# An expert network behind a two-dimensional Fourier transform: rows stored as two fp16 halves and loaded by DMA transpose in both expert layers

### Which function is being tuned?

```python
X = np.fft.fft(x, axis=1)
X = np.fft.fft(X, axis=2)
x = X.real.astype(np.float32).reshape(B * S, D)
# layer 1; layer 2 is the same, with logits of normalised rows against expert_emb, over tau
logits = x @ w_gate
expert_idx = np.argmax(logits, axis=1)
probs = softmax(logits)
for e in range(E):
    mask = expert_idx == e
    h = np.maximum(x[mask] @ w1[e], 0.0)
    out[mask] = probs[mask, e, None] * (h @ w2[e])
```

### What does the change do?

The Fourier part stores each row as two fp16 halves: ScalarE writes the high half into the row buffer, and VectorE the low half (`rows_low`), before GpSimd may send the rows. The pitch of these rows grows from 258 to 264 fp32 words, 1056 bytes. The first layer then loads a block transposed by the DMA, as the second already does, and `turn`, both `x_part` and their PSUM tile are gone. The input of the Fourier part comes as two arrays, direct and mirrored columns; from batch 1 on the sum of the two is made by an accumulating load that GpSimd issues, and of the sixteen fold sums that VectorE did per batch eight remain. In the first layer ScalarE copies the down product from PSUM to a tile `raw` (`rows_raw`), and squares, maxima, high and low halves are taken from that copy. The splitting of the first layer's weights on VectorE is cut in four pieces. GpSimd's loop over batches is unrolled. Unchanged lines of the diff are cut.

```diff
+    direct = x[:, rows, 1:P + 1].transpose(0, 3, 1, 2, 4, 5)
+    mirror = x[:, rows[:, ::-1], D - 1:P - 1:-1].transpose(0, 3, 1, 2, 4, 5)
     d = 1 + np.arange(P)
     edge = np.stack([x[:, 0, d], x[:, N // 2, d], x[:, 0, (D - d) % D], x[:, N // 2, (D - d) % D]])
     return {
-        "x_fold": np.ascontiguousarray(fold).reshape(B, 2, P, 2 * NC * D),
+        "x_direct": np.ascontiguousarray(direct).reshape(B, P, 2, 2 * NC * P),
+        "x_mirror": np.ascontiguousarray(mirror).reshape(B, P, 2, 2 * NC * P),
...
+            def first_x(h):
+                for i, t in enumerate(("x_direct", "x_mirror")):
+                    sp.dma_start(xin[:, i, h], a[t][0, :, h]).then_inc(sm[f"x_first{h}"], 16)
+            def load_x(b):
+                if b > 1:
+                    sp.wait_ge(sm["fold"], FOLDS * (b - 2) + 2)
+                else:
+                    for h in range(2):
+                        sp.wait_ge(*x_summed(0, h))
...
+            def sum_x(b):
+                pool.wait_ge(*x_here(b))
+                nc.gpsimd.dma_start(xin[:, b % 2], a["x_mirror"][b], accum_op=ALU.add, max_dma_last_dim=4 * 2 * NC * P).then_inc(sm[f"x_sum{b % 2}"], 16)
...
                 for c in range(NT):
-                    wait_alone(pool, sm["pool_passed"], sm["row_built"], ROWSTEP * b + c // 4 + 1 + 2 * c + 2)
+                    if c == NT // 2 and b + 4 < B:
+                        sum_x(b + 4)
+                    wait_alone(pool, sm["pool_passed"], sm["row_low"], NT * b + c + 1)
...
                     scale = sAB[:, par, 0, c:c + 1]
-                    s.activation(rowbuf[:, at_:at_ + 2, 0:P], ab[:, par, c, :, 0:P], ACT.Identity,
+                    s.activation(rowparts[:, at_:at_ + 2, 0:P], ab[:, par, c, :, 0:P], ACT.Identity,
                                  scale=scale).then_inc(sm["row_built"], 1)
-                    s.activation(rowbuf[:, at_:at_ + 2, P:D], ab[:, par, c, ::-1, P:0:-1], ACT.Identity,
+                    s.activation(rowparts[:, at_:at_ + 2, P:D], ab[:, par, c, ::-1, P:0:-1], ACT.Identity,
                                  scale=scale).then_inc(sm["row_built"], 1)
...
+                j = i - 2
+                if i < 2:
+                    dve.wait_ge(*x_summed(b, i))
+                    if b:
+                        dve.wait_ge(sm["fold"], FOLDS * b)
+                    for q in range(2):
+                        last = v.tensor_tensor(sides[:, q, i], xin[:, b % 2, i, 0:NC * P], xin[:, b % 2, i, NC * P:],
+                                               ALU.subtract if q else ALU.add)
                 else:
-                    j = i - 6
-                    dve.wait_ge(sm["fold"], 8 * b + 6)
+                    dve.wait_ge(sm["fold"], FOLDS * b + 2)
                     for q in range(2):
-                        last = v.tensor_tensor(folds[:, 2 * j + q].rearrange("p c d -> p (c d)"), sides[:, q, 0, 0],
-                                               sides[:, q, 1, 0], ALU.subtract if j else ALU.add)
-                    last.then_inc(sm["fold"], 1)
+                        last = v.tensor_tensor(folds[:, 2 * j + q].rearrange("p c d -> p (c d)"), sides[:, q, 0],
+                                               sides[:, q, 1], ALU.subtract if j else ALU.add)
+                last.then_inc(sm["fold"], 1)
+            def first_sum(h):
+                dve.wait_ge(sm[f"x_first{h}"], 32)
+                for s in range(2):
+                    part_ = slice(s * NC * P, (s + 1) * NC * P)
+                    last = v.tensor_tensor(xin[:, 0, h, part_], xin[:, 0, h, part_], xin[:, 1, h, part_], ALU.add)
+                last.then_inc(sm[f"x_sum_first{h}"], 1)
...
+            def pieces(q):
+                n = w_cols[q] // 4
+                return [slice(j * n, (j + 1) * n) for j in range(4)]
             def weight_high(i):
                 dve.wait_ge(sm["w_scale"], i + 1)
                 dve.wait_ge(sm["w_sumsq"], 2 * i + 2)
                 place_free(dve, i)
-                v.tensor_scalar(part(i, 0)[:, 0, :], staged(i)[0][:, 0:w_cols[0]], wsc[:, i % 2, 1, 0:1], None,
-                                ALU.mult).then_inc(sm["w_hi0"], 1)
+                for piece in pieces(0):
+                    last = v.tensor_scalar(part(i, 0)[:, 0, piece], staged(i)[0][:, piece], wsc[:, i % 2, 1, 0:1], None, ALU.mult)
+                last.then_inc(sm["w_hi0"], 1)
             def weight_low(i, q):
                 dve.wait_ge(sm[f"w_hi{q}"], i + 1)
-                v.scalar_tensor_tensor(part(i, q)[:, 1, :], staged(i)[q][:, 0:w_cols[q]], wsc[:, i % 2, 1, q:q + 1],
-                                       part(i, q)[:, 0, :], ALU.mult, ALU.subtract).then_inc(sm["w_lo"], 1)
+                for piece in pieces(q):
+                    last = v.scalar_tensor_tensor(part(i, q)[:, 1, piece], staged(i)[q][:, piece], wsc[:, i % 2, 1, q:q + 1],
+                                                  part(i, q)[:, 0, piece], ALU.mult, ALU.subtract)
+                last.then_inc(sm["w_lo"], 1)
...
+            def rows_low(b, par, c0, c1):
+                for c in range(c0, c1):
+                    at_ = 2 * slot(par, c)
+                    dve.wait_ge(sm["row_built"], ROWSTEP * b + c // 4 + 1 + 2 * c + 2)
+                    for j, src in ((0, ab[:, par, c, :, 0:P]), (1, ab[:, par, c, ::-1, P:0:-1])):
+                        last = v.scalar_tensor_tensor(rowparts[:, at_:at_ + 2, D + j * P:D + (j + 1) * P], src,
+                                                      sAB[:, par, 0, c:c + 1], rowparts[:, at_:at_ + 2, j * P:(j + 1) * P],
+                                                      ALU.mult, ALU.subtract)
+                    last.then_inc(sm["row_low"], 1)
...
-                    for i in range(4):
-                        ahead(i)
+                    ahead(0)
+                    ahead(1)
+                    if b >= 2:
+                        rows_low(b - 2, par, 2, 5)
                     spectrum(b, 0)
                     if b >= 2:
                         ext_columns(b - 2)
-                    ahead(4)
-                    ahead(5)
+                        rows_low(b - 2, par, 5, 8)
                     largest(b - 1, opp)
                     spectrum(b, 1)
-                    ahead(6)
+                    ahead(2)
                     route_first(b - 1, opp)
+                    if b >= 2:
+                        rows_low(b - 2, par, 8, NT)
                     spectrum(b, 2)
                     route_b(b - 1, T1, ids[:], opp, oob[:])
                 if prep is not None:
                     weight_scales(prep)
                 spectrum(b, 3)
-                ahead(7)
+                ahead(3)
+                if not first:
+                    rows_low(b - 1, opp, 0, 2)
...
             ext_columns(E - 2)
+            rows_low(B - 2, 0, 2, 8)
             largest(B - 1, 1)
             weight_scales(3)
             weight_high(3)
-            weight_low(3, 0)
+            rows_low(B - 2, 0, 8, NT)
             route_first(B - 1, 1)
             route_b(B - 1, T1, ids[:], 1, oob[:])
+            weight_low(3, 0)
+            rows_low(B - 1, 1, 0, 4)
...
-                    sp.wait_ge(sm["t_done"] if first_layer else sm["h_done"], (b - 1) * (1 if first_layer else 4))
+                    sp.wait_ge(sm["h_done"], 4 * (b - 1))
                     sp.wait_ge(sm["tail_in"], b - 1)
                 src = rows[layer][bass.ds(first_row, BLK)]
-                if first_layer:
-                    sp.dma_start(xin[:, par].rearrange("p h c -> p (h c)"),
-                                 src.rearrange("(p h) c -> p (h c)", h=2)).then_inc(sm[f"x_in{par}"], 16)
-                else:
-                    sp.dma_start(xT[:, par].rearrange("p q c n -> p (q c) n"), src.bitcast(F16)[:, 0:2 * D],
-                                 transpose=True).then_inc(sm[f"x_in{par}"], 16)
-                    sp.dma_start(tin[:, par], src[:, D:ROW].rearrange("(h p) c -> p h c", h=2)).then_inc(sm[f"t_in{par}"], 16)
+                sp.dma_start(xT[:, par].rearrange("p q c n -> p (q c) n"), src.bitcast(F16)[:, 0:2 * D],
+                             transpose=True).then_inc(sm[f"x_in{par}"], 16)
+                sp.dma_start(tin[:, par], src[:, D:ROW].rearrange("(h p) c -> p h c", h=2)).then_inc(sm[f"t_in{par}"], 16)
...
-            def turn(b, par, m):
-                if not first_layer:
-                    return
+            def up(b, par, m):
+                e = pe.value_load(at(blocks[0:1, 0, :], b), min_val=0, max_val=E - 1)
                 pe.wait_ge(sm[f"x_in{par}"], 16 * (m + 1))
-                if later(b, 1):
-                    pe.wait_ge(sm["x_hi"], b)
-                    pe.wait_ge(sm["x_lo"], b)
-                for r in range(2):
-                    for c in range(KC):
-                        last = t.transpose(t_ps[:, c, r * P:(r + 1) * P], xin[:, par, r, c * P:(c + 1) * P], ident[:])
-                last.then_inc(sm["t_done"], 1)
-            def up(b, par, m):
```

(134 more changed lines are left out.)

68 lines of the change are left out of this document (26 added, 42 removed).

### What did one profiled run look like?

One profiled execution on the slowest core, in us unless ns is written; L12 is line 12 of the kernel. 1 busy time (PEld: TensorE's weight loads), 2 busy tenths in 40 slices (PEclk: granted clock), 3 DMA queues, 4 the chain that ended last, 5 costly groups with the idle time before them and its releaser, 6 DMA issues. The chain is left out here.

```text
span 2733.6 us, 78081 instructions
## 1 busy us (share of the span) xinstructions
PE 2538.6 (93%) x21544; PEld 2176.6 (80%) x21545; DVE 1631.8 (60%) x5490; ACT 1136.6 (42%) x2732; POOL 744.9 (27%) x715
## 2 busy tenths in 40 slices
PE   7989629999999999999999959999999999999997
PEld 4656418888888888888888848888888888888886
DVE  7888657888787888787888843333333333333332
ACT  1545654555555555555555523232323232323232
POOL 0577751222222222222222211111111111111111
PEclk9999859999999999999999979999999999999999
DMA  6564751222222222222221543212121212121210
GB/s 254 194 243 167 259 161 41 78 78 78 78 78 74 77 70 78 77 78 73 78 75 59 205 150 50 52 47 54 46 53 45 54 46 51 46 54 46 50 46 22
DMA packets 219727, 243.80 MB, mean 89 GB/s; under 512 B 152609, under 2 KB 175149, under 8 KB 212913
## 3 DMA queue, kind: packets, MB, share of 16 engines
q1 hardware_dynamic: 187136, 147.88, 19.7%
q0 software_dynamic: 29040, 76.53, 7.9%
q10 hardware_dynamic: 3392, 17.84, 1.8%
HBM read 117.14 MB, written 101.87 MB: 80 GB/s over the span
## 5 line engine op out<-in xcount | busy, mean ns | idle before, releaser
L1435 PE MATMUL m_y_ps<-wall,m_h 128*128 x9888 | 1133.4, 275 | 23.8 <-DVE m_h L1654 10.9
L1411 PE MATMUL m_h_ps<-m_xT,wall 128*128 128x256 f16 x9888 | 1116.3, 273 | 19.2 <-DMA m_xT<-rows 15.8
L1435 PEld LDWEIGHTS m_y_ps<-wall,m_h 128*128 128x128 f16 x9888 | 956.9, 98 | 170.5 <-issue 39.5
L1411 PEld LDWEIGHTS m_h_ps<-m_xT,wall 128*128 x9888 | 967.4, 98 | 136.0 <-issue 20.3
L1514 ACT ACTIVATE m_h<-m_h_ps 128x512 f16<-128x512 f32 x824 | 481.3, 598 | 877.5 <-PE m_h_ps L1411 876.0
L1654 DVE SCALAR_TENSOR_TENSOR m_h<-m_h_ps,m_h 128x512 f16<-128x512 f32 x824 | 550.6, 689 | 371.6 <-ACT m_h L1514 359.4
L1839 POOL DMA_INDIRECT rows<-m_xout,m_dest x206 | 227.3, 1103 | 883.5 <-DVE m_xout L1660 841.7
L1839 POOL DMA_INDIRECT out<-m_xout,m_dest x206 | 200.3, 972 | 907.1 <-ACT m_xout L1526 873.8
L517 POOL DMA_INDIRECT rows<-rowbuf,dest x192 | 236.5, 1232 | 136.6 <-ACT rowbuf L560 86.2
L1543 ACT ACTIVATE m_sq<-m_y_ps 128x256 f32<-128x256 f32 x206 | 77.1, 379 | 340.8 <-PE m_y_ps L1435 340.8
L1673 DVE TENSOR_SCALAR m_sc<-m_tailB,winv 128x2 f32<-128x2 f32 x103 | 23.6, 229 | 277.4 <-PE m_y_ps L1435 277.4
(11 more groups left out here) (227 smaller groups left out, 1842.2 us busy)
## 6 DMA issues: line engine op xcount, KB each, us to landing
m_xin<-rows SPq DMA_DIRECT2D x103, 258.0 KB
wall<-in_x_fold SPq DMA_DIRECT2D x16, 1536.0 KB, 8.5
m_wf<-in_moe_w SPq DMA_DIRECT2D x32, 512.0 KB, 5.8
w_parts<-m_wparts SPq DMA_DIRECT2D x16, 1024.0 KB, 8.5
wall<-w_parts ACTq DMA_DIRECT2D x16, 1024.0 KB, 4.9
wall<-in_moe_w SPq DMA_DIRECT2D x28, 512.0 KB, 7.4
w2t<-in_w_turned SPq DMA_DIRECT2D x16, 512.0 KB, 3.8
rows<-zrow SPq DMA_DIRECT2D x14, 258.0 KB, 5.5
```

Source lines behind the costliest of these rows:

```text
L1411: last = t.matmul(h_ps[:, f // 2, f % 2, :], w[:, wp, c, f * P:(f + 1) * P], xT[:, par, xp, c, :], start=(n == 0), stop=(n == 3 * KC - 1))
L1435: last = t.matmul(y_ps[:, r, 0:cols], h[:, par, hp, f, r * P:(r + 1) * P], w[:, wp, f, 0:cols], start=(n == 0), stop=(n == 3 * FC - 1))
```

### How long did it take before?

| what | value |
|---|---|
| time, median of 3 | 2739.41 us |
| profiled execution, its own time | 2735.43 us |
| its span in the trace | 2733.6 us |
| TensorE matmul busy | 2538.6 us (93%) |
| VectorE busy | 1631.8 us (60%) |
| ScalarE busy | 1136.6 us (42%) |
| GpSimd busy | 744.9 us (27%) |
| mean granted TensorE clock | 0.973 of 2.4 GHz |

### What was expected?

TensorE was taken to bound the first expert layer, GpSimd and VectorE nearly equally the Fourier part. 2739 us - 65 (first layer: 46 transposes, 19 wait) + 10 (Fourier part) = 2684 us, range 2658 to 2716.

### Did it help?

Change in run time: +0.67%.

The changed kernel takes 2755.77 us (median of 4 runs, 2750.28 to 2763.23) against 2738.68 us before in the same runs: a ratio of 1.0067, 95% interval 1.0054 to 1.0081. It is slower by 0.7%; the forecast was 2684 us, 2.0% faster.

| stretch (from the timeline of TensorE) | before | after | difference | forecast |
|---|---|---|---|---|
| start to the first up product of layer one | 403.8 us | 435.7 us | +31.9 | +10 |
| start to the first down product of layer one | 418.9 us | 449.0 us | +30.1 | |
| first to last down product of layer one | 1180.6 us | 1164.0 us | -16.6 | -65 |
| from there to the end | 1134.1 us | 1135.3 us | +1.2 | 0 |

What follows compares the result with a forecast made beforehand.

Steps and rivals of the forecast that it cites:

- Transposes off TensorE, 46 us: First expert layer: removing each block's four transposes gains 0.44 us per block, about 46 us over 103 blocks.
- The wait ahead of the down product, 19 us: First expert layer: ScalarE's early copy-out ends most of the second product's 19.1 us wait; up to 25 us, 19 taken.
- VectorE loses an instruction per block there, so it does not take over.: First expert layer: VectorE, busy 729.8 of 900 us, gets less work and does not replace TensorE as limit.
- The Fourier part, 10 us lost: Fourier part: VectorE's saved fold sums (7.6 us) and added low halves (8.4 us) nearly cancel per batch; bubbles cost 10 us.
- The strongest counter-case: Fourier part: GpSimd waits for VectorE's low halves every batch, 10 us or more each; 80 us lost, 2755 us; slower 0.06.

### Why was the prediction wrong?

The forecast was 65 us gained in the first expert layer, 10 us lost in the Fourier part, 2684 us in all. The kernel became 17 us slower. With VectorE's loop over the experts written out in both kernels, the change gains 47.9 us of the first layer; as the kernels stand, that loop takes back 31.2 us of them, and the Fourier part loses 31.9. The forecast had nothing for the loop and 10 us for the Fourier part, so 31 us of the miss are the loop's and 22 the Fourier part's. The main cause is the loop of VectorE in the first layer: with that loop alone written out, the changed kernel takes 2694.8 us, 0.9862 of the kernel before.

- **Transposes off TensorE, 46 us.** Right. With VectorE's loop written out in both kernels, the first layer (first to last down product) takes 1156.3 us with the transposes and 1108.4 us with the transposing load, 47.9 us less, of which about 5 us are shorter waits ahead of the down product. A block's four transposes took 0.60 us, but the next product started 0.44 us after their start; the 0.44 us was the figure to take.
- **The wait ahead of the down product, 19 us.** The step that failed was to read it as the wait until the product of the block before was read out of its tile, which ScalarE's early copy would end. The profile before named other releasers, the two halves of the hidden values (10.9 us for VectorE's, 8.2 us for ScalarE's). The wait stayed (23.8 us before, 21.7 after in the whole kernel). Much of it belonged to VectorE's loop: with the loop written out, the waits of the down product in 620 to 1550 us fell from 19.5 to 8.1 us in the kernel before without any other change, and in the changed kernel to 2.8 us.
- **"VectorE loses an instruction per block there, so it does not take over."** This is the step that cost most. Busy shares said so (729.8 of 900 us), but VectorE also has an idle time at every turn of its loop, 3.8 to 4.4 us before the change, and the forecast never looked at it. The change moved transfers into it. The row load used to wait for VectorE's copy of the rows' last columns and started 10.8 us before VectorE's last instruction of a turn; now it waits for the up product that reads its buffer and starts 5.6 us before it. The store of the split weights and the load of the next ones, 2 MB, stand behind it in SyncE's order. They now start 2.6 to 3.6 us before VectorE jumps back instead of 8.6 to 9.6 us, and VectorE idles 5.5 to 6.9 us. Then the routing counts come 3.5 us late, TensorE waits, and runs the next product partly at 1.2 GHz (7.25 us instead of 5.58, at a mean granted clock of 0.77). The loop costs 55.6 us of the first layer instead of 24.4: 31 of the 48 us that were gained. With only the store put ahead of the row load, VectorE's idle time went back to 3.7 to 3.8 us, the first layer became 29.4 us shorter, and the kernel took 2724.3 us, 0.9963 of the kernel before.
- **The Fourier part, 10 us lost.** Mis-sized: it lost 31.9 us. The forecast set 24 low-half instructions at 0.35 us against eight fold sums at 0.95 us and called it even. They took 0.48 us each, and back to back one started every 0.40 us, so 9.5 to 11.5 us a batch; cut to 2 of 128 columns they still took 0.217 us, one every 0.13 us. The estimate scaled a long instruction down by its columns and took too little for the part that does not shrink. The Trainium skill, "VectorE: DVE Perf Modes", section "The TRN2 errata — SBUF-src ops pay a fixed extra latency per instruction", states that such instructions pay a fixed extra latency each; the traces agree as far as that a part does not shrink, with 0.217 us for 4 columns and 0.48 us for 256. The larger part is not the work in the columns: taking 46 us of it away shortened the Fourier part by 12.2 us only; with the low halves off altogether and GpSimd waiting for ScalarE again, by 46.3 us, to 14.4 us less than before the change. So the loads and fold sums alone gain 14 us, and the low halves in VectorE's order, ahead of the row writes, cost 46. How much of the 34 us that the columns do not explain is the fixed part of the short instructions (176 at 0.13 us, an estimated 23 us of VectorE), and how much their place in the order, stays open.
- **The strongest counter-case** named GpSimd waiting for low halves, with 80 us lost and 2755 us. The time came out so, but by luck for the most part, since the reason holds only in part: GpSimd's waits between writes rose from 9 to 42 us and the Fourier part lost 32 us, not 80; the rest of the missed gain went into VectorE's loop.

What VectorE waits for at the jump can be read from the DMA queue that carries instructions. At the six jumps its first packet starts 1.1 to 1.2 us after VectorE's last instruction in the kernel before, and VectorE idles 3.8 to 4.4 us; in the changed kernel it starts 2.7 to 3.7 us after it, and VectorE idles 5.5 to 6.9 us; with the store put ahead of the row load it starts at 1.1 us again, and VectorE idles 3.7 to 3.8 us. The Trainium skill, "Runtime: NRT & Kernel Launch", section "Instruction fetch mechanics", states that a taken branch to a page that is no longer held has to fetch it by DMA before the engine goes on. The traces agree with this: the packets start later when 2 MB of transfers are under way at the jump, and VectorE starts later by about as much. The view of the DMA queues does not say which engine a packet is for; that these are VectorE's is concluded from their times. Writing the loop out also saves the program 2612 instructions, so not all that it gave back is the jump's: the two blocks at each jump gave back 42.0 of 55.6 us in the changed kernel, and 10.0 of 24.4 us in the kernel before.

### What carries over to other kernels?

Before an engine is called not the limit, look at its idle times without a releaser at the turns of its loops, at which time they come, and which transfers are under way then; a change that delays a load also delays everything behind it in the same queue. When work moves to an engine that feeds another one in order, price it by an instruction of its own size, and count the place in the order as a cost beside the work. A gain that is missing in the sum can sit at six of a hundred blocks: the distances from one product to the next, block by block, showed it where busy shares did not.

### What was not expected of the hardware?

- VectorE's loop of seven turns cost the kernel before 24.4 us of the first layer, with about 4 us of idle time at each of six jumps: with the loop written out it takes 2711.8 us, 0.9907 of itself.
- Idle time at a jump grew from about 4 to about 6 us when 2 MB of transfers of another queue began 2.6 to 3.6 us ahead of it.
- After a wait of 3.5 us TensorE ran the following product of 48 matmuls in 7.25 instead of 5.58 us, at a mean granted clock of 0.77, so that this wait cost about half as much again as it lasted.
- A VectorE instruction on 4 columns with two operands in SBUF took 217 ns, on 256 columns 480 ns; back to back, one started every 133 and 396 ns.
